# The slot maxima of a batch: four small matmul groups and an extra column replaced by a fourfold reduction and one transpose

## What was changed

VectorE's reduction reads each logit four times through a broadcast view and writes the batch's maxima in four copies, 128 columns. TensorE transposes them in one instruction. The column for the old maximum goes: VectorE reduces the 128 columns to `lmax_new`, and a second VectorE instruction takes the maximum of that and the old value.

```diff
--- before.py
+++ after.py
@@ -136,7 +136,8 @@
         smax = [bump(f"smax{i}", [P, H]) for i in range(2)]
         ssum = [bump(f"ssum{i}", [P, H]) for i in range(2)]
         srec = [bump(f"srec{i}", [P, H]) for i in range(2)]
-        lmax = bump("lmax", [P, SLOTS])
+        lmax = bump("lmax", [P, 4, SLOTS])
+        lmax_new = bump("lmax_new", [P, 1])
         alpha = [bump(f"alpha{i}", [P, 1]) for i in range(2)]
         dlog = bump("dlog", [P, TILES, SLOTS])
         dexp = bump("dexp", [P, TILES, SLOTS])
@@ -903,12 +904,14 @@
 
                 dve.wait_ge(sem("consts"), 1)
                 dve.wait_ge(sem("l_sb"), b * TILES + TILES)
-                dve.tensor_reduce(lmax[:, :], batch_logits(b).rearrange("p t s -> p s t"), AX.X, ALU.max).then_inc(sem("lmax"), 1)
+                dve.tensor_reduce(lmax[:, :, :], batch_logits(b).rearrange("p t s -> p s t")[:, None, :, :].to_broadcast([P, 4, SLOTS, TILES]), AX.X, ALU.max).then_inc(sem("lmax"), 1)
 
             def new_max(b, par):
 
                 dve.wait_ge(sem("lmaxT_ps"), b + 1)
-                dve.tensor_reduce(slot_max[par][:, :], b_tail[:, 0:P + 1], AX.X, ALU.max).then_inc(sem("m_ready"), 1)
+                dve.tensor_reduce(lmax_new[:, :], b_tail[:, 0:P], AX.X, ALU.max).then_inc(sem("lmax_new"), 1)
+                dve.wait_ge(sem("lmax_new"), b + 1)
+                dve.tensor_tensor(slot_max[par][:, :], lmax_new[:, :], slot_max[1 - par][:, :], ALU.max).then_inc(sem("m_ready"), 1)
 
             def d_sub(b):
                 dve.wait_ge(sem("mb_ps"), b + 1)
@@ -1248,12 +1251,7 @@
                 pe.wait_ge(sem("lmax"), b + 1)
                 if not (isinstance(b, int) and b == 0):
                     pe.wait_ge(sem("slot_acc"), b)
-                for j in range(PAIRS):
-                    pe.matmul(b_tail[32 * j:32 * (j + 1), 0:P], lmax[:, :], ident[:, :], start=True, stop=True, tile_position=(0, 32 * j))
-                for j in range(PAIRS):
-                    last = pe.matmul(b_tail[32 * j:32 * (j + 1), P:P + 1], ident[0:SLOTS, 0:SLOTS], slot_max[1 - par][0:SLOTS, :], start=True, stop=True,
-                                     tile_position=(0, 32 * j))
-                last.then_inc(sem("lmaxT_ps"), 1)
+                pe.transpose(b_tail[:, 0:P], lmax[:, :, :].rearrange("p g s -> p (g s)"), ident[:, :]).then_inc(sem("lmaxT_ps"), 1)
 
             def mb_t(b, par):
```

## The program it belongs to

```python
def _moe_ref(x, phi, w1, w2):            # x: attention output, 4608 x 512
    logits = x @ phi                     # 4608 x 32
    d = logits - logits.max(0, keepdims=True)
    d = np.exp(d)
    d /= d.sum(0, keepdims=True) + 1e-09
    slot_input = d.T @ x                 # 32 x 512
    ...                                  # h = relu(slot_input[e] @ w1[e]); slot_out[e] = h @ w2[e]
    c = logits - logits.max(1, keepdims=True)
    ...                                  # softmax over the slots
    return c @ slot_out
```

## Where the time went without the edit

| | |
|---|---|
| time, median of 3 runs | 467.62 us (467.18 to 469.67) |
| the profiled execution | 467.73 us, span 465.9 us |
| TensorE (PE) busy | 443.9 us, 95% |
| VectorE (DVE) busy | 315.8 us, 68% |
| ScalarE (ACT) busy | 253.9 us, 54% |
| GpSimd (POOL) busy | 259.8 us, 56% |
| mean granted TensorE clock | 0.996 |

### Its profile

The page is one execution under the profiler, slowest core; times in us unless marked ns, Lnnn a source line. Parts: engine busy times, 40 slices in busy tenths (PEclk is TensorE's granted clock), DMA queues, the critical chain, the costliest instruction groups (busy, mean ns, idle before and its releaser), DMA issues.

```text
span 465.9 us, 10079 instructions
## 1 busy us (share of the span) xinstructions
PE 443.9 (95%) x3562; PEld 351.0 (75%) x3562; DVE 315.8 (68%) x532; ACT 253.9 (54%) x550; POOL 259.8 (56%) x351
## 2 busy tenths in 40 slices
PE   6789999999999999999789999999999999999996
PEld 6677888888888875444467888888888888888875
DVE  5858687777768783745458897777777777777311
ACT  2564857667585853215248665555555555565210
POOL 3898786787888321112005336666666666666540
PEclk9998999999999999999999999999999999999999
DMA  8989998897979546999800146666666666666652
GB/s 259 277 221 291 334 310 211 322 298 269 338 196 302 192 185 237 353 386 395 324 1 1 46 78 132 136 131 135 132 135 135 136 135 135 136 133 131 135 124 47
DMA packets 125503, 91.72 MB, mean 197 GB/s; under 512 B 104856, under 2 KB 104864, under 8 KB 123552
## 3 DMA queue, kind: packets, MB, share of 16 engines
q1 hardware_dynamic: 125472, 91.32, 71.0%
HBM read 66.13 MB, written 9.44 MB: 162 GB/s over the span
## 4 chain that ended last, share of the span: by engine, by line
PE 42%; SPq 36%; DVE 6%; DMA 6%; issue 5%; ACT 4%; POOL 1%; DVEq 0%; ACTq 0%
SPq L459 32%; PE banks L1167 8%; PE banks L1219 5%; DMA wslot<-in_moe_w 4%; PE banks L1155 4%; PE banks L1235 3%; SPq L448 3%; PE banks L1271 3%; PE banks L1199 2%; PE banks L1399 2%; PE banks L1243 2%; PE banks L1419 2%; PE banks L1518 1%; PE banks L1175 1%; PE banks L1519 1%
## 5 line engine op out<-in xcount | busy, mean ns | idle before, releaser
L1518 PE MATMUL banks<-wo_hi,uh 128*128 128x512 f32 x288 | 112.7, 391 | 0.4 <-POOL ul L578 0.4
L1519 PE MATMUL banks<-wo_lo,uh 128*128 128x512 f32 x288 | 112.1, 389 | 0.0
L1520 PE MATMUL banks<-wo_hi,ul 128*128 128x512 f32 x288 | 112.1, 389 | 0.0
L578 POOL TENSOR_TENSOR ul<-u_col,uh 128x1024 fp32r<-128x1024 f32 x30 | 72.2, 2406 | 30.4 <-ACT uh L607 30.4
L499 POOL TENSOR_TENSOR attn<-attn,srec 128x576 f32<-128x576 f32 (+1 forms) x40 | 46.0, 1149 | 39.3 <-DVE srec L878 39.3
L803 ACT ACTIVATE sq<-u,usum 128x1024 f32<-128x1024 f32 x36 | 41.5, 1153 | 41.2 <-DVE u L1088 41.2
L1518 PEld LDWEIGHTS banks<-wo_hi,uh 128*128 128x128 f32 x288 | 54.1, 188 | 12.4 <-issue 0.8
L1520 PEld LDWEIGHTS banks<-wo_hi,ul 128*128 128x128 f32 x288 | 54.0, 188 | 11.3
L1519 PEld LDWEIGHTS banks<-wo_lo,uh 128*128 128x128 f32 x288 | 54.1, 188 | 11.0
L1078 DVE TENSOR_REDUCE nmax<-banks 128x1 f32<-128x1024 f32 x36 | 43.6, 1220 | 17.5 <-PE banks L1495 17.4
L1088 DVE SCALAR_TENSOR_TENSOR u<-banks,ex 128x1024 f32<-128x1024 f32 x36 | 43.8, 1222 | 15.2 <-ACT ex L796 15.0
(11 more groups left out here) (166 smaller groups left out, 743.7 us busy)
## 6 DMA issues: line engine op xcount, KB each, us to landing
wslot<-in_moe_w SPq DMA_DIRECT2D x14, 2048.0 KB, 10.1
u_col<-u_blk SPq DMA_DIRECT2D x240, 64.0 KB, 2.2
qb<-in_q SPq DMA_DIRECT2D x32, 256.0 KB, 6.3
out<-osb SPq DMA_DIRECT2D x32, 256.0 KB, 2.6
vraw<-in_v SPq DMA_DIRECT2D x8, 640.0 KB, 5.3
kraw<-in_k SPq DMA_DIRECT2D x7, 640.0 KB, 8.1
vraw<-in_v SPq DMA_DIRECT2D x8, 512.0 KB, 3.9
kraw<-in_k SPq DMA_DIRECT2D x7, 512.0 KB, 7.1
```

What stands on the lines that cost most here:

```text
L578: pool.tensor_tensor(ul[par][:, :, :].rearrange("p c (q t) -> p (c q) t", q=4), v, uh[par][:, :, :].bitcast(F32).rearrange("p c (q t) -> p ...
L1518: pe.matmul(ps[4 + par], uh[par][:, c, :], wo_hi[:, c, :], start=(c == 0), stop=False)
L1519: pe.matmul(ps[4 + par], uh[par][:, c, :], wo_lo[:, c, :], start=False, stop=False)
L1520: last = pe.matmul(ps[4 + par], ul[par][:, c, :], wo_hi[:, c, :], start=False, stop=(c == FC - 1))
```

## A guess before measuring

TensorE was taken to bound the attention stage's steady batches. Six batches' saving of 2.2 us, minus 0.65 us (seventh) and 0.3 us (last), plus a little hiding, gave 1.5 us saved: 466.1 us, range 464.3 to 467.9.

## On the chip

Run time went up by 1.8%.

The changed kernel takes 475.48 us (median of 4 runs, 473.21 to 480.28), the kernel before 468.25 us beside it (median of 4, 467.18 to 469.67). The ratio is 1.0177, 95% interval 1.0133 to 1.0221: slower by 1.8%, about 8 us, outside the range of the prediction.

What follows compares the result with a forecast made beforehand.

Steps and rivals of the forecast that it cites:

- VectorE's idle of 0.58 us: Steady batches: 0.65 us of extra VectorE work meets 0.58 us of idle behind it, so most is absorbed.
- TensorE's saving of 0.37 us: Steady batches: one transpose replaces two groups of matmuls, saving 0.37 us a batch, 2.2 us over six.
- The reduction, estimated at 0.9 us: VectorE's reduction, now reading 640 elements, was to take 0.9 us, 0.45 us more than before.
- The second part of the maximum, put at 0.2 us: VectorE's added one-column operation in the maximum: 0.15 us by its like, about 0.2 us with its wait.
- The seventh and the last batch: Seventh batch: 0.65 us paid in VectorE's chain; last batch, all serial: 0.3 us more, some perhaps hidden by weight transfer.
- the weight transfers move with the end of attention: After attention: weight transfers, each issued as a buffer comes free, move with attention's end; no separate size given.
- The way to the other side: Each batch: TensorE waits at the transpose, delayed subtraction holds next scores; 0.3 us net lost, about 470.2 us; slower: 0.09.
- the margin: Steady batches: between reduction's end at 105.86 us and TensorE's work on it from 106.45 us; nearly closes but holds.

## Review

### Why the prediction was wrong

Main cause: the fourfold reduction made VectorE 0.85 us longer in each batch (1.29 us in place of 0.44 us), ahead of a sequence of work through VectorE, ScalarE and TensorE that had almost no slack. With it alone put back to 32 outputs the kernel took 467.54 us, 1.0014 times the time before (0.9985 to 1.0043), where the changed kernel took 475.48 us, 1.0177 times.

- **The prediction let VectorE's idle of 0.58 us in each batch absorb most of VectorE's extra work: this step failed.** That idle stood behind VectorE's subtraction of the row maxima, and ScalarE takes that subtraction's result at once (it ended at 108.22 us, ScalarE began at 108.25 us). From the reduction the work goes on without a pause: sums, row maximum and subtraction on VectorE, then on ScalarE the exponential, the copies of `aT`, `qT` and six pieces of `kblk`, and the copy `lt`, which a small TensorE matmul takes. In the kernel before, `lt` was ready just as TensorE came for it, as its timeline shows:

```profile
109.95 1.52 ACT L607 ACTIVATE kblk<-banks 64x128 f32<-64x128 f32 x6
...
111.49 0.28 ACT L607 ACTIVATE lt<-banks 128x128 f32<-128x128 f32 x1
...
111.86 0.37 PE L1243 MATMUL banks<-fold,lt 128*128 128x32 f32 x2
```

The copy ended at 111.77 us and the matmul began at 111.86 us. With the change TensorE stood idle 0.59 us there, and the period of a batch rose from 20.56 to 21.35 us, 0.79 us for 0.85 us more of reduction.
- **It held that TensorE alone bounds the batch, so that TensorE's saving of 0.37 us would show each time, 2.2 us in all: this failed too.** TensorE was 95% busy, and in the steady batches the chain of waits went through nothing else, but a second loop, through VectorE and ScalarE, was just as long. With the one transpose kept, the reduction back at 0.44 us and the first part of the maximum in PSUM (three of four groups of slots left out), the period stayed at 20.55 us and the time at 1.0001 of before (0.9978 to 1.0024): TensorE waited 0.39 us for `lt` in place of working.
- **The reduction, estimated at 0.9 us, took 1.29 us.** The estimate was drawn between a reduction of 160 elements 128 bytes apart (0.44 us) and one of 1280 elements that lie side by side (1.48 us); this one reads 640 elements 128 bytes apart. Made to read neighbours it took 0.82 us, and the kernel 470.99 us. The Trainium skill (SBUF — State Buffer, section "Door 1: The DMA port swizzle") says that each access that crosses to a new 16-byte line pays a penalty; the trace agrees in direction, 0.47 us over 640 elements, about 0.7 ns each. Even with the reduction at 0.82 us the kernel was slower than before, so with this term as estimated the forecast of a saving would still have been wrong.
- **The second part of the maximum, put at 0.2 us, took 1.07 us in the six steady batches** and ended each time with a GpSimd operation; in the seventh and the last, with GpSimd idle, it took 0.16 us. With one input in PSUM it took 0.16 us in all eight, and the kernel was still at 474.13 us. The term was mis-sized fivefold and cost nothing that was measured; it stands behind the subtraction that ScalarE waits for and just ahead of VectorE's idle, so that idle could absorb it.
- **The seventh and the last batch** were put at 0.65 and 0.3 us more; the traces show 0.85 and 0.74 us. That the weight transfers move with the end of attention held: the transfer issued behind the last logits moved from 179.47 to 186.55 us.
- **The way to the other side that the prediction named came near to what happened, but not at both of its places.** It had TensorE wait at the transpose and the delayed subtraction hold the next scores, and put 0.3 us a batch on it, net of TensorE's saving, where 0.79 us was measured. TensorE did wait 0.32 us at the transpose, where the prediction had said that the margin holds. But the chain of waits doesn't pass through that place, and with the reduction at 0.82 us the wait was gone and the period was still 0.29 us above that of before. What held the next scores was `lt`, copied late because the subtraction of the row maxima came late.

### What to carry to other kernels

A TensorE that is busy all the time, with a chain of waits that goes only through it, doesn't say that the other engines have slack: before counting a saving on it or a delay as absorbed, follow the data from the changed instruction through each engine in order, and compare the end of each hand-over with the start of its taker. An idle gap of an engine absorbs a delay only for what stands behind the gap. And size a reduction from one with the same distance between its elements.

### What the runs showed of the hardware

A VectorE operation of two inputs on one column of 128 partitions, both in SBUF, took 1.07 us when it began 0.5 us into a GpSimd operation that reads SBUF and lasts 1.54 us, and ended with it; with one input in PSUM it took 0.16 us beside the same operation. Where it began 0.02 us into that operation, once in the kernel with the reduction put back alone, it took 1.53 us (its eight instructions, minimum/median/maximum in ns):

```profile
L914 DVE TENSOR_TENSOR slot_max<-lmax_new,slot_max x8: 159/1072/1532, 46.4 to 182.0; 128x1 f32<-128x1 f32 x8
```

The Trainium skill says so (SBUF — State Buffer, section "Who interferes with whom"): a DVE instruction with two SBUF inputs contends with a GpSimd instruction that reads SBUF, and the port pair that they share is an exclusive lock. The trace agrees: VectorE's operation ended when GpSimd's did, and GpSimd's kept its 1.54 us.

A reduction of 640 elements in groups of five took 0.82 us reading neighbours and 1.29 us reading elements 128 bytes apart.
